# ScalarE's order within a row tile of masked attention: exponentials of the next tile ahead of the copies of the turned tile

### What does this kernel compute?

```python
# q, k, v: (2, 8, 768, 64); proj: (64, 6)
q_bits = (einsum('bhsd,dk->bhsk', q, proj) > 0)      # the same for k
mask   = bucket(q_bits)[:, :, :, None] == bucket(k_bits)[:, :, None, :]
scores = where(mask, scale * (q @ k^T), -1e9)
attn   = exp(scores - max(scores))
attn   = attn / (sum(attn) + 1e-9)
x      = attn @ v                                     # to (1536, 512)
x      = (silu(x @ w_gate) * (x @ w_val)) @ w_out     # d_ff 1536
h      = x @ w_in                                     # d_ff 2048
out    = (max(h, 0) + alpha * min(h, 0)) @ w_out2
```

### What does the change do?

ScalarE's step issues the exponentials of the next tile first and the two copies of the turned tile second. The instructions and their waits are the same ones.

```diff
@@ block.scalar, def step(i, j, t)
                 last = isinstance(i, int) and 2 * i + j == HEADS - 1
-                for hf in range(2):
-                    read_unit(i, j, ("P", t, hf))
                 if t < NT - 1:
                     exps(i, j, t + 1)
                 elif not last:
                     exps(i, j + 1, 0)
+                for hf in range(2):
+                    read_unit(i, j, ("P", t, hf))
                 if t in (1, GROUP + 1) and has_before(i, j):
                     x_high(*at(i, j - 1), t // GROUP)
```

### Where does the old version spend its time?

One profiled execution on the slowest core, in us unless ns is written; L12 is line 12 of the kernel. 1 busy time (PEld: TensorE's weight loads), 2 busy tenths in 40 slices (PEclk: granted clock), 3 DMA queues, 4 the chain that ended last, 5 costly groups with the idle time before them and its releaser, 6 DMA issues.

```text
span 913.1 us, 15071 instructions
## 1 busy us (share of the span) xinstructions
PE 876.2 (96%) x4928; PEld 796.4 (87%) x4928; DVE 580.6 (64%) x950; ACT 430.5 (47%) x769; POOL 351.0 (38%) x289
## 2 busy tenths in 40 slices
PE   5899999999999989999999999999999999999998
PEld 3778777777877879999999998999999999889987
DVE  1799999999999977888303434434888700544333
ACT  2678777887877864434222222224344322222222
POOL 5533344433344213455533322333545543323321
PEclk9999999999999999999999999999999999999999
DMA  4000000100002001211122212214122112222111
GB/s 124 27 27 27 26 26 26 52 26 26 26 26 73 1 1 46 69 48 56 53 64 77 67 63 69 69 34 156 52 69 63 51 53 75 70 69 64 51 57 69
DMA packets 70853, 48.53 MB, mean 53 GB/s; under 512 B 5552, under 2 KB 65456, under 8 KB 70832
## 3 DMA queue, kind: packets, MB, share of 16 engines
q1 hardware_dynamic: 70832, 48.26, 17.4%
HBM read 45.10 MB, written 3.15 MB: 53 GB/s over the span
## 4 chain that ended last, share of the span: by engine, by line
PE 85%; DVE 9%; issue 4%; ACT 1%; DMA 0%; POOL 0%; SPq 0%; DVEq 0%; ACTq 0%; POOLq 0%
PE psum L1009 21%; PE psum L1011 21%; PE psum L1010 21%; PE psum L876 9%; PE psum L959 6%; DVE negmax L683 3%; DVE pt_lo L673 2%; PE psum L929 2%; PE psum L932 2%; DVE o_sum L724 1%; PE psum L899 1%; PE psum L943 1%; ACT pt_hi L483 1%; PE psum L898 1%; DVE rbias L694 1%
## 5 line engine op out<-in xcount | busy, mean ns | idle before, releaser
L413 POOL TENSOR_TENSOR w_lo<-w_raw,w_hi 128x1024 fp32r<-128x1024 f32 x74 | 177.6, 2400 | 275.3 <-ACT w_hi L517 275.3
L1009 PE MATMUL psum<-x_hi,w_hi 128*128 128x384 f32 x640 | 214.7, 335 | 1.7 <-DVE gf L829 1.7
L1011 PE MATMUL psum<-x_hi,w_lo 128*128 128x384 f32 x640 | 214.2, 335 | 0.0
L1010 PE MATMUL psum<-x_lo,w_hi 128*128 128x384 f32 x640 | 213.9, 334 | 0.0
L517 ACT ACTIVATE w_hi<-w_raw 128x1024 fp32r<-128x1024 f32 x74 | 78.3, 1060 | 173.3 <-PE psum L1011 173.2
L800 DVE RECIPROCAL expg<-expg 128x768 f32<-128x768 f32 x24 | 118.9, 4953 | 40.2 <-ACT expg L576 40.2
L1009 PEld LDWEIGHTS psum<-x_hi,w_hi 128*128 128x128 f32 x640 | 120.1, 188 | 4.4 <-issue 2.3
L1010 PEld LDWEIGHTS psum<-x_lo,w_hi 128*128 128x128 f32 x640 | 120.2, 188 | 1.3
L1011 PEld LDWEIGHTS psum<-x_hi,w_lo 128*128 128x128 f32 x640 | 120.1, 188 | 0.0
L827 DVE TENSOR_SCALAR neg<-psum,alpha_c 128x384 f32<-128x384 f32 x64 | 39.3, 614 | 103.7 <-PE psum L1011 103.7
L483 ACT ACTIVATE pt_hi<-psum 128x384 fp32r<-128x384 f32 x192 | 83.8, 489 | 43.1 <-PE psum L876 42.6
(11 more groups left out here) (78 smaller groups left out, 1470.9 us busy)
## 6 DMA issues: line engine op xcount, KB each, us to landing
w_raw<-moe_w_in SPq DMA_DIRECT2D x30, 256.0 KB, 2.7
w_raw<-moe_w_out SPq DMA_DIRECT2D x30, 256.0 KB, 2.8
w_raw<-moe_w_gate SPq DMA_DIRECT2D x24, 256.0 KB, 3.0
w_raw<-moe_w_val SPq DMA_DIRECT2D x24, 256.0 KB, 3.3
w_raw<-moe_w_out SPq DMA_DIRECT2D x32, 192.0 KB, 2.6
raw<-q SPq DMA_DIRECT2D x16, 192.0 KB, 2.4
raw<-k SPq DMA_DIRECT2D x16, 192.0 KB, 2.5
raw<-v SPq DMA_DIRECT2D x16, 192.0 KB, 3.1
```

The source lines that it names most:

```text
L413: nc.gpsimd.tensor_tensor(w_lo[:, slot, :], w_raw[:, slot, :], w_hi[:, slot, :].bitcast(fp32), ALU.subtract).then_inc(wlo_ok, 1)
L1009: nc.tensor.matmul(dst, ah, bh, start=first and n == 0, stop=False)
L1010: nc.tensor.matmul(dst, ah, bl, start=False, stop=False)
L1011: ins = nc.tensor.matmul(dst, al, bh, start=False, stop=last and n == len(pairs) - 1)
```

### What were the times without the change?

| what | value |
|---|---|
| median of 3 timed executions | 910.77 us (910.66 to 911.2) |
| span of the profiled execution | 913.1 us |
| PE (TensorE matmul) busy | 876.2 us, 96% |
| DVE (VectorE) busy | 580.6 us, 64% |
| ACT (ScalarE) busy | 430.5 us, 47% |
| POOL (GpSimd) busy | 351.0 us, 38% |

### Faster or slower?

The edit cost 9.8% of the run time.

| | before | with the change |
|---|---|---|
| median | 910.99 us (910.66 to 911.52, 4 executions) | 1000.6 us (999.79 to 1001.3, 4 executions) |
| span of the profiled execution | 913.1 us | 998.6 us |
| VectorE busy, whole span | 580.6 us | 575.1 us |
| ScalarE busy, whole span | 430.5 us | 430.6 us |

The ratio is 1.0982, 95% interval 1.0967 to 1.0998: 89.6 us slower. ScalarE and VectorE have the same instructions as before, and VectorE's busy time even fell by 5.5 us, so the time went into waits.

The account below looks back on a forecast made before the run. The prediction took one closed ring of ScalarE and VectorE work for each attention tile as the bound: its terms gave 4.4 us against 3.28, 1.1 us more for each of 95 tiles, 107 us, so 1018 us, range 985 to 1050.

Parts of the forecast that it names:

- A closed ring for each tile: Attention stage: bias, exponentials, pt_hi, pt_lo, maximum and the next bias follow one another, 4.4 us a tile against 3.28.
- VectorE set the pace before, closely followed by TensorE: Attention stage before the change: VectorE sets the pace at 3.28 us a row tile, with TensorE close behind.
- TensorE, with about 3 us of work a tile, is no longer near the limit: Attention stage with the change: TensorE's about 3 us a tile fits within the longer turn of 4.4 us.
- The size of the turn, 4.4 us and so 107 us more: Attention stage: 4.4 us against 3.28, so 1.1 us more for each of 95 tiles, 107 us.
- The remaining terms: Parts of the turn: pt_hi to pt_lo 0.52, to maximum 0.94, maximum 0.95, bits 0.41, handovers about 0.1 us.
- The feed-forward stages: Stages outside attention: the prediction said the change leaves them untouched.
- The way to the other side, ScalarE's 31.3 us of waits filled: Attention stage: ready exponentials fill ScalarE's transpose waits, pt_lo hardly delayed, about 900 us; faster by over 0.2% got 4%.

### Why was the prediction right, and what it had wrong in size?

The change made the kernel 89.6 us slower, 911.0 to 1000.6 us. The main cause: the copies of the turned tile now stand behind exponentials that wait for VectorE's bias, and VectorE's next work waits for the copies. The two engines take turns where they had run side by side. VectorE's idle time ahead of the subtraction pt_lo rose from 4.3 us in 220 us to 76.5 us in 280 us, all of it ended by pt_hi, and a row tile takes 4.18 us instead of 3.28.

**A closed ring for each tile** (forecast: bias, exponentials, pt_hi, pt_lo, maximum, bias). Right. The timeline shows a turn of 3.67 us without a gap above 0.04 us. An extra copy of 0.51 us on ScalarE between exponentials and pt_hi added 42 us (1042.4 us); the same copy behind pt_hi added nothing (1000.2 us). Making the bias ahead of the bucket bits took 38.5 us away (962.1 us), where 0.41 us a tile, 39 us, was to be expected. The new order in every other tile gave 951.0 us, 40 of the 89.6 us.

**VectorE set the pace before, closely followed by TensorE.** Right in that both had a part: with two of TensorE's products left out the kernel before took 896.4 us, 14.8 us less, and with VectorE's bias made shorter it took 904.2 us, 7.0 us less. Which of the two came first isn't shown; from 60 to 280 us TensorE was busy for 208.63 us and VectorE for 205.75. VectorE had so little idle time that most of its new wait turned into time: ahead of pt_lo it waited 72.2 us more for the same 67 row tiles, which took 60 us longer. The bias, 4.7 us shorter in sum over the stretch, and the wait ahead of the query bits, 6.1 us before and 0.4 after, gave most of the rest back.

**TensorE, with about 3 us of work a tile, is no longer near the limit.** Right, though its clock fell, which the prediction had not said, and its busy time rose from 3.11 to 3.60 us a tile. The granted clock between 60 and 340 us was 0.89 in the mean, which is a mixture of the two levels, 2.4 GHz for most of the time and 1.2 GHz for about a fifth ((1 - 0.89) / 0.5 = 0.22), and TensorE idled for 39 of the 280 us. With the two products left out the changed kernel still took 998.2 us, at a clock of 0.87. The slower clock was a companion of the loss and not its cause. The Trainium skill says in "TensorE: Matmul & The Clock Gate", Part 1, that the clock is throttled by default and that activity releases it to its full level. The trace agrees: the mean was 0.89 where TensorE idled for 14% of the time, and 1.00 in the feed-forward stages from 420 us on, where it idled for about 1%.

**The size of the turn, 4.4 us and so 107 us more.** Too large: 4.18 us and 89.6 us, 17 us less. The terms of the forecast add up to 4.37 us, and rounding that to 4.4 makes 3 of the 17 us. Two terms were mis-sized, by the mean of the 66 turns from 60 to 340 us. The exponentials were put at 1.05 us up to the next instruction, and it was 0.98: the read-back of their sum starts at 143.57 us and ends at 143.76, while the copy behind it starts at 143.66 already. Scale and bias were put at about 0.4 us, and they took 0.32 (0.07 from the scale's start to the bias's, and 0.25 for the bias, whose mean had itself fallen from 308 to 247 ns). These 0.07 and 0.08 us make the other 14 us over 95 tiles. The remaining terms held: 0.51 us from pt_hi to pt_lo, 0.94 to the maximum, 0.95 for the maximum, 0.41 for the bits, and about 0.1 for the handovers, 0.06 from the bias's end to the exponentials and 0.03 from the maximum's end to what follows. The feed-forward stages were untouched, as forecast: from the last pt_lo to the end both kernels take 577.4 us.

**The way to the other side, ScalarE's 31.3 us of waits filled.** It happened and was worth nothing. The idle time ahead of pt_hi went to 0.0, but ScalarE waited 94.1 us ahead of the exponentials, because the bias isn't ready before VectorE wants pt_hi. When the bias was made early and TensorE's scores with it, the wait for pt_hi vanished (0.2 us in 240 us) and 57.5 us came back (943.1 us). What held the rest is open in part: the waits point to a second circle, where pt_lo, now later, frees the PSUM banks that the transposes need (23.5 us of TensorE's waits in 240 us). With those same early orders, ScalarE's old and new order took 946.3 and 943.1 us. So the new order cost nothing in a kernel whose pace was set elsewhere; here it was costly because the instruction put in front waits for an engine that waits for the one behind it.

### What carries over to other kernels?

An engine that works off its instructions in order, as ScalarE does here, passes the wait of the first one on to all that stand behind it. Before reordering, ask who writes the semaphore that the moved instruction waits for, and what that engine needs next; if it is the instruction moved behind, a ring closes, and if its length, added start to start, is more than the old pace, it is the new one. What can stand behind the ring's handover, and is shorter than the wait there, leaves it for nothing: the 0.41 us of bucket bits moved behind the bias gave back 38.5 us.

Idle time filled on an engine with slack is no gain; 31.3 us of ScalarE's waits vanished here while the kernel lost 89.6 us. A fix that breaks one ring may lengthen another through the buffers: look at what else the delayed instruction frees.

### What did the runs show of the hardware?

A bias of 128x1 took from 141 to 944 ns on VectorE in the kernel before. The long cases end together with a GpSimd instruction, as here (timeline of the kernel before, other engines left out):

```profile
113.06 1.00 POOL L403 TENSOR_TENSOR x_lo<-xf,x_hi 64x384 f32 x1 [8.60 <-ACT x_hi L506]
...
113.63 0.44 DVE L694 SCALAR_TENSOR_TENSOR rbias<-negmax 128x1 f32<-128x1 f32 x1
...
116.49 0.51 POOL L347 TENSOR_SCALAR ksplit<-raw 128x384 fp32r<-128x384 f32 x1
116.74 0.27 DVE L694 SCALAR_TENSOR_TENSOR rbias<-negmax 128x1 f32<-128x1 f32 x1
```

The biases end at 114.07 and 117.01 us, GpSimd's instructions at 114.06 and 117.00 us. It is so for all of them: of the 68 biases from 60 to 280 us, 34 took at least 259 ns, and each of these began while a GpSimd instruction ran and ended at most 0.02 us after one ended; the other 34 took at most 151 ns and met none. With the maximum given as a per-row scalar instead of a second tensor input, 68 biases all took 196 to 207 ns, though 28 of them began while a GpSimd instruction ran, and the kernel took 904.2 instead of 911.25 us. The Trainium skill states the rule in "SBUF — State Buffer", section "SBUF: two separate sides": a VectorE instruction with two SBUF inputs and a GpSimd instruction that reads SBUF exclude each other for the whole instruction. The trace agrees, with the 34 long biases and the 34 short ones.

One SBUF input does not protect every instruction. In the kernel with the one-input bias the addition in the row sums, a tensor_scalar on 128x3 elements with one SBUF input and a constant, took 257 ns in the mean against 175 before. Six of its 23 cases took 0.54 to 0.56 us, and each of them ended at most 0.03 us after a GpSimd instruction. In the kernel that also has the bias ahead of the bits, one took 0.68 us, to 150.36 us, where a GpSimd instruction ended at 150.34 us. The constant alone is not the cause: the scale, too, is a tensor_scalar with one SBUF input and a constant, on 128x1 elements, and in the kernel before none of its 68 cases took over 155 ns, though 35 of them began while a GpSimd instruction ran. Whether it is the three elements instead of one was not tested.
